# Splitting side work into small pieces inside each group, and making M beside tile 0

### What does this kernel compute?

```python
qn = q / (np.linalg.norm(q, axis=1, keepdims=True) + 1e-06)
kn = k / (np.linalg.norm(k, axis=1, keepdims=True) + 1e-06)
s = kn.transpose(0, 2, 1) @ qn / tau            # 256 x 256 for each batch
a = exp(s - s.max(-1)); a /= a.sum(-1) + 1e-09
x = (v @ a).reshape(12032, 256)                 # q, k, v: (2, 6016, 256)
h = x @ w_in                                    # w_in: 256 x 2048
g = maximum(h, 0) + alpha * minimum(h, 0)       # alpha: one for each of the 2048 columns
y = g @ w_out                                   # w_out: 2048 x 256
```

### What does the change do?

- In the head only M pairs 0 and 1 are made before group 0. Pairs 2 and 3 are made inside group 0, pairs 4 to 7 in groups 2 to 5, from slices of `w_in` loaded for them, and split one group later. The first `w_out` parts and two of the six late squares and sums are done before these two pairs.
- In every group the new token operands for the next tile are split early in the group, between the first and second X copies on ScalarE and after the first block's slope on VectorE, one or two at a time. The last is split in group 6 where it was in group 7 (tile 0: group 7 as before, at its start where it was at its end).
- The token load for the tile after the next is issued two groups before the end of a tile.
- For the second batch, M is made behind `down(G - 1, 1)`, with four slices in flight where there were two, and split in the next group. The softmax steps begin one group later and their pieces are placed elsewhere within a group.
- The sums of tile 0's late rows and the `w_out` splits are spread over more groups. On VectorE the lo split of a group's last block comes behind the next group's first add.

In `M_AT`, 0 and 1 name the batch. `square_late`, `add_late` and `load_exp` hold instructions that stood inline before.

```diff
+    M_FIRST = 4
+    SLICES = 4
...
-        M_AT = {M_TILE * JP + jp + 1: jp for jp in range(JP)}
-        SOFT = SOFT_TILE * JP
+        M_AT = {jp - 2: (0, jp) for jp in range(M_FIRST, JP)}
+        M_AT.update({M_TILE * JP + jp + 1: (1, jp) for jp in range(JP)})
+        M_SPLIT = {G + 1: what for G, what in M_AT.items()}
+        SOFT = SOFT_TILE * JP + 1
         SUMS_G, ROOT_G, BROADCAST_G, SCALE_G, EXP_G, MOVE_G = (SOFT + n for n in range(6))
...
-        LATE_AT = {0: LATE_SUBS[0:3], 1: LATE_SUBS[3:6]}
-        W_OUT_AT = {2 * n - 1: n for n in range(1, FJ // 4)}
-        V_ACT = {0: (B11,), 1: (B22,), 2: (T1,), 3: (T3,), 4: (T2, B21), 6: (T4,)}
-        V_DVE = {1: (B11, "T1"), 2: (B22, "T3"), 3: (T1, "T2"), 4: (T3,), 5: (T2, B21, "T4"), 7: (T4,)}
-        V_ACT_FIRST = {2: (B11, B22), 3: (T1,), 4: (T3,), 5: (T2, B21), 6: (T4,)}
-        V_DVE_FIRST = {2: (B11, "T1"), 3: (B22, "T3"), 4: (T1, "T2"), 5: (T3, T2, B21, "T4"), 7: (T4,)}
+        LATE_STEPS = (3, LATE - 1)
+        LATE_AT = {0: LATE_SUBS[2:4], 1: LATE_SUBS[4:5], 2: LATE_SUBS[5:6]}
+        W_AT = {G: (2 * G + 2, 2 * G + 3) for G in range(1, JP - 1)}
+        V_ACT = {0: (B11,), 1: (B22,), 2: (T1,), 3: (T3,), 4: (T2,), 5: (B21,), 6: (T4,)}
+        V_DVE = {0: (B11, "T1"), 1: (B22, "T3"), 2: (T1, "T2"), 3: (T3,), 4: (T2,), 5: (B21, "T4"), 6: (T4,)}
+        V_ACT_FIRST = {2: (B11,), 3: (B22,), 4: (T1,), 5: (T3, T2), 6: (B21,), 7: (T4,)}
+        V_DVE_FIRST = {2: (B11, "T1"), 3: (B22, "T3"), 4: (T1, "T2"), 5: (T3, T2), 6: (B21, "T4"), 7: (T4,)}
...
+            sp.wait_ge(at_ready, 1)
+            for jp in range(M_FIRST, JP):
+                load_slice(jp)
+            for n in range(2, FJ // 4):
+                sp.wait_ge(w_lo_ready, 4 * (n - 1))
+                load_w_out(n)
+            sp.wait_ge(m_done, JP)
+            for n in range(PAIR_RING):
+                load_pair(n)
+            load_v(2)
+            for T in range(1, ALL):
+                store(T - 1, 0)
+                store(T - 1, 1)
                 for n in range(JP):
                     G = T * JP + n
+                    if n == JP - 2 and T + 2 < ALL:
+                        load_v(T + 2)
...
                         sp.wait_ge(at_ready, 2)
-                        load_slice(0)
-                        load_slice(1)
-                    if G in M_AT and M_AT[G] + 2 < JP:
-                        sp.wait_ge(m_done, JP + M_AT[G] + 1)
-                        load_slice(M_AT[G] + 2)
-                if T + 2 < ALL:
-                    load_v(T + 2)
+                        for jp in range(SLICES):
+                            load_slice(jp)
+                    if G in M_AT and M_AT[G][1] + SLICES < JP:
+                        sp.wait_ge(m_done, JP + M_AT[G][1] + 1)
+                        load_slice(M_AT[G][1] + SLICES)
...
-            late_blocks(0, 2)
-            channel_sums(0)
-            late_blocks(2, 5)
+                if i == len(PIECES) - 2:
+                    channel_sums(0)
+            late_blocks(0, 3)
             broadcast_rq(0)
-            late_blocks(5, 9)
+            late_blocks(3, 7)
             transpose_probs(0)
-            late_blocks(9, LATE)
+            late_blocks(7, 8)
             pe.wait_ge(at_ready, 1)
             pe.wait_ge(w_in_loaded, 16)
-            for jp in range(JP):
-                if jp >= len(m_ps):
-                    pe.wait_ge(m_out, jp - len(m_ps) + 1)
-                make_m(m_ps[jp % len(m_ps)], w_raw[:, :, jp * 2 * P:(jp + 1) * 2 * P])
+            for jp in range(2):
+                make_m(m_ps[jp], w_raw[:, :, jp * 2 * P:(jp + 1) * 2 * P])
+            late_blocks(8, LATE)
...
                 up(T, jp, Z, S1, T1, True).then_inc(z_done, 1)
                 if G > 0:
                     down(G - 1, 0)
+                else:
+                    make_m(m_ps[2], w_raw[:, :, 2 * 2 * P:3 * 2 * P])
                 pe.wait_ge(x_copied, 4 * G + 1)
                 up(T, jp, X, S2, T2, False).then_inc(x_done, 1)
+                if G > 0:
+                    down(G - 1, 1)
+                else:
+                    make_m(m_ps[3], w_raw[:, :, 3 * 2 * P:4 * 2 * P])
                 if G in M_AT:
                     pe.wait_ge(c11_done, G + 1)
-                    pe.wait_ge(slice_loaded[M_AT[G] % 2], 16 * (M_AT[G] // 2 + 1))
-                    make_m(Y, w_slice[:, M_AT[G] % 2, :, :])
+                    b, made = M_AT[G]
+                    pe.wait_ge(slice_loaded[made % SLICES], 16 * (made // SLICES + b * JP // SLICES))
+                    make_m(Y, w_slice[:, made % SLICES, :, :])
...
                 if G == MOVE_G:
                     pe.wait_ge(c11_done, G + 1)
                     transpose_probs(1)
-                if G > 0:
-                    down(G - 1, 1)
                 pe.wait_ge(x_copied, 4 * G + 2)
                 up(T, jp, X, S3, T3, False).then_inc(x_done, 1)
...
+            split_v_hi(0, T2)
             take_root(0)
+            load_exp()
+            split_v_hi(0, B21)
             copy_rq(0)
+            split_v_hi(0, T4)
             exponentials(0)
             copy_at(0)
+            act.wait_ge(sigma_ready, 1)
+            for j in range(4):
+                split_w_hi(j)
+            square_late(*LATE_SUBS[0])
+            square_late(*LATE_SUBS[1])
             act.wait_ge(row_inv_ready, 1)
-            take_m(0, 0)
-            for jp in range(JP):
-                if jp + 1 < JP:
-                    take_m(0, jp + 1)
+            for jp in range(2):
+                take_m(0, jp)
                 split_m_hi(0, jp)
-            act.wait_ge(sigma_ready, 1)
-            split_w_hi(0)
             for G in range(GROUPS):
                 T, jp = G // JP, G % JP
                 take_x(G, 0, 0)
+                if jp == 1 and T > 0:
+                    take_y(T - 1, 1)
                 if G > 0:
                     split_g_hi(G - 1, 3)
-                if jp == 1 and T > 0:
-                    take_y(T - 1, 1)
-                take_x(G, 1, 3)
+                if G == 0:
+                    square_late(*LATE_AT[G][0])
                 if G == ROOT_G:
                     take_root(1)
+                if G == EXP_G:
+                    exponentials(1)
+                if G in M_SPLIT:
+                    split_m_hi(*M_SPLIT[G])
+                if T + 1 < ALL:
+                    for op in (V_ACT_FIRST if T == 0 else V_ACT).get(jp, ()):
+                        if T == 0:
+                            act.wait_ge(acc1_done, op // 2 + 1)
+                        split_v_hi(T + 1, op)
+                take_x(G, 1, 3)
+                if G == 0:
+                    take_m(0, 2)
+                if G == 1:
+                    split_m_hi(0, 3)
+                for sub in LATE_AT.get(G, ())[G == 0:]:
+                    square_late(*sub)
                 if G == BROADCAST_G:
                     copy_rq(1)
...
                 if G == MOVE_G:
                     copy_at(1)
                 if G in M_AT:
-                    take_m(1, M_AT[G])
+                    take_m(*M_AT[G])
                 take_x(G, 2, 1)
                 split_g_hi(G, 0)
+                if G == 0:
+                    split_m_hi(0, 2)
                 take_x(G, 3, 2)
+                if G == 0:
+                    take_m(0, 3)
                 split_g_hi(G, 1)
                 split_g_hi(G, 2)
                 if jp == 0 and T > 0:
                     take_y(T - 1, 0)
-                if G in M_AT:
-                    split_m_hi(1, M_AT[G])
-                if G in W_OUT_AT:
-                    split_w_hi(W_OUT_AT[G])
...
+                if G == SUMS_G:
+                    nc.scalar.activation(warm[:, :], ones[:, 0:1], ACT.Sqrt)
+                if G == ROOT_G:
+                    load_exp()
+                for j in W_AT.get(G, ()):
+                    split_w_hi(j)
...
-                if T + 1 < ALL:
-                    for op in (V_ACT_FIRST if T == 0 else V_ACT).get(jp, ()):
-                        if T == 0 and op == B11:
-                            act.wait_ge(acc1_done, len(LATE_SUBS))
-                        split_v_hi(T + 1, op)
...
+            split_v_lo(0, T2)
             clamp_sums(0)
             invert_norms(0)
+            split_v_lo(0, B21)
+            mix_v(0, "T4")
             scale_scores(0)
+            split_v_lo(0, T4)
             invert_row_sums(0)
-            mix_m(0, 0)
-            for jp in range(JP):
-                if jp + 1 < JP:
-                    mix_m(0, jp + 1)
+            dve.wait_ge(sigma_ready, 1)
+            for j in range(4):
+                split_w_lo(j)
+            add_late(*LATE_SUBS[0])
+            add_late(*LATE_SUBS[1])
+            for jp in range(2):
+                mix_m(0, jp)
                 split_m_lo(0, jp)
-            dve.wait_ge(sigma_ready, 1)
-            split_w_lo(0)
-            added = 0
             for G in range(GROUPS):
                 T, jp = G // JP, G % JP
-                if G > 0:
```

(134 more changed lines are left out.)

38 lines of the change are left out of this document (14 added, 24 removed).

### What did one profiled run look like?

The page is one execution under the profiler, slowest core; times in us unless marked ns, Lnnn a source line. Parts: engine busy times, 40 slices in busy tenths (PEclk is TensorE's granted clock), DMA queues, the critical chain, the costliest instruction groups (busy, mean ns, idle before and its releaser), DMA issues.

```text
span 1211.3 us, 13465 instructions
## 1 busy us (share of the span) xinstructions
PE 1126.4 (93%) x4876; PEld 928.4 (77%) x4876; DVE 871.9 (72%) x1365; ACT 630.5 (52%) x1033; POOL 3.1 (0%) x10
## 2 busy tenths in 40 slices
PE   8968989999999999999877799999999999999998
PEld 7856768887887887787766678788788788788797
DVE  5767886875875886786556568768778678687666
ACT  5555555554554653654534355455465455555554
POOL 1000000000000000000000000000000000000000
PEclk9988999999998999999978899999999999999999
DMA  9702002112112000001100010010100100100000
GB/s 372 305 1 68 1 1 97 43 49 93 51 52 70 35 1 31 35 18 35 52 11 16 12 63 1 1 70 1 35 35 1 35 35 1 66 1 1 35 1 31
DMA packets 18771, 56.45 MB, mean 47 GB/s; under 512 B 1808, under 2 KB 5904, under 8 KB 16784
## 3 DMA queue, kind: packets, MB, share of 16 engines
q1 hardware_dynamic: 18704, 55.59, 12.7%
HBM read 43.26 MB, written 12.32 MB: 46 GB/s over the span
## 4 chain that ended last, share of the span: by engine, by line
PE 72%; DVE 17%; ACT 6%; issue 3%; DMA 2%; SPq 0%; ACTq 0%; DVEq 0%
PE y_ps L406 34%; PE x_ps L386 18%; PE z_ps L386 8%; PE p_ps L386 5%; DVE h L775 4%; DVE g_lo L782 4%; DVE h L767 4%; PE s_ps L336 3%; ACT h L572 2%; PE p_ps L378 2%; DMA v_stage<-v_t 2%; DVE acc L797 1%; DVE v_lo L680 1%; DVE m_lo L760 1%; ACT y_stage L593 1%
## 5 line engine op out<-in xcount | busy, mean ns | idle before, releaser
L572 ACT ACTIVATE h<-x_ps,sigma 128x512 f32<-128x512 f32 (+1 forms) x384 | 261.6, 681 | 402.0 <-PE x_ps L386 352.5
L406 PE MATMUL y_ps<-g_hi,w_hi 128*128 128x512 f32 (+1 forms) x768 | 303.1, 395 | 1.8 <-ACT y_stage L593 1.8
L406 PE MATMUL y_ps<-g_lo,w_hi 128*128 128x512 f32 (+1 forms) x768 | 298.7, 389 | 0.0
L406 PE MATMUL y_ps<-g_hi,w_lo 128*128 128x512 f32 (+1 forms) x768 | 298.2, 388 | 0.0
L782 DVE TENSOR_TENSOR g_lo<-h,g_hi 128x512 fp32r<-128x512 f32 (+1 forms) x384 | 250.8, 675 | 62.4 <-ACT g_hi L582 62.4
L767 DVE SCALAR_TENSOR_TENSOR h<-z_ps,sigma,h 128x512 f32<-128x512 f32 (+1 forms) x192 | 141.9, 739 | 204.5 <-ACT h L572 203.5
L775 DVE SCALAR_TENSOR_TENSOR h<-h,alpha_sb 128x512 f32<-128x512 f32 (+1 forms) x384 | 274.4, 736 | 3.4
L582 ACT CAST g_hi<-h 128x512 fp32r<-128x512 f32 (+1 forms) x384 | 233.8, 609 | 77.6 <-DVE h L775 68.1
L386 PE MATMUL x_ps<-v_hi,m_hi 128*128 128x512 f32 (+1 forms) x384 | 153.7, 400 | 33.0 <-ACT h L572 32.9
L406 PEld LDWEIGHTS y_ps<-g_hi,w_hi 128*128 128x128 f32 x768 | 147.1, 192 | 34.6 <-DVE g_lo L782 5.3
L406 PEld LDWEIGHTS y_ps<-g_lo,w_hi 128*128 128x128 f32 x768 | 146.3, 191 | 27.3
(11 more groups left out here) (90 smaller groups left out, 855.3 us busy)
## 6 DMA issues: line engine op xcount, KB each, us to landing
stage<-qk SPq DMA_DIRECT2D x11, 1024.0 KB, 14.7
v_stage<-v_t SPq DMA_DIRECT2D x20, 512.0 KB, 4.6
y_t<-y_stage SPq DMA_DIRECT2D x20, 512.0 KB, 2.8
pair<-qk SPq DMA_DIRECT2D x18, 512.0 KB, 3.6
late<-qk SPq DMA_DIRECT2D x2, 1024.0 KB, 14.1
w_raw<-w_in SPq DMA_DIRECT2D x1, 2048.0 KB, 21.1
y_stage<-w_out SPq DMA_DIRECT2D x4, 512.0 KB, 4.7
pair<-w_in SPq DMA_DIRECT2D x8, 256.0 KB, 2.8
```

The source lines that it names most:

```text
L406: product = nc.tensor.matmul(y_ps[t][oc][:, 0:H], w_part[:, j, ws], g_part[:, k, 0:H], start=jp == 0 and k < 2 and w_part is w_hi and g_pa ...
L572: nc.scalar.mul(h[:, k, 0:H], X[:, 0:H], sigma[:, j:j + 1]).then_inc(x_copied, 1)
```

### How long did it take before?

| quantity | before |
|---|---|
| time, median of 3 | 1212.21 us |
| the profiled execution's time | 1213.03 us |
| its span | 1211.3 us |
| TensorE (PE) busy | 1126.4 us (93%) |
| VectorE (DVE) busy | 871.9 us (72%) |
| ScalarE (ACT) busy | 630.5 us (52%) |
| mean granted TensorE clock | 0.968 |
| chain that ended last | PE 72%, DVE 17%, ACT 6%, issue 3%, DMA 2% |

### What was expected?

TensorE was taken to bound the kernel wherever it is not left waiting; gains of 30 (tile starts), 12 (head), 24 (second batch's M) and 6 us (clock elsewhere) sum to 72 us, so 1140 us, between 1115 and 1168 us.

### Did it help?

Run time went down by 8.5%.

The kernel after takes 1107.46 us in the median of four runs (1105.71 to 1109.05), the kernel before, run in turn with it, 1210.09 us (1205.29 to 1214.49). The ratio is 0.9152, with a 95% interval of 0.911 to 0.9195.

A forecast was written before the change was run, and what follows sets the result against it.

The forecast's parts named there:

- the waits named at tile starts: At tile starts, TensorE's 32.4 us in 11 waits for the next tile's last lo split would go: 30 us gained.
- the clock outside the head and tile 5: Elsewhere in the kernel, the clock was to give back some 6 us.
- the discount on tile 5: Second batch's M, 600 to 715 us: 24 us taken from 22.6 us idle, less about 3, and 17 of lost clock.
- head and tile 0: First X copy at about 71 us, 17 us sooner, with six pairs of M returning into tile 0: net gain 12 us.
- the charge for tile 0: Six pairs of M return into tile 0: about 10 us of TensorE, partly in idle gaps, and more VectorE work.
- The risk that was named: Small pieces inside the X copy chain lose 1 us in each of 96 groups: about 1236 us; slower by over 1%: 0.03.

### Why was the prediction right in direction and too small in size?

**The main cause.** The kernel became 8.5% faster (1107.46 against 1210.09 us) because work beside the chain of products no longer makes TensorE wait. With the same 4876 products its idle time fell by 69.4 us, and since the clock then stayed at its upper level (0.998 in place of 0.968 in the mean), its busy time fell by 37.7 us. The work had stood at the ends of groups on ScalarE and VectorE, ahead of the next group's first X copy (ScalarE's copy out of the PSUM bank of the X products) or the next tile's first product. The largest part is the token operands: with their table, load and places alone put back the kernel took 1168.97 us, with M's mixing and splitting alone 1120.21 us. With these two, M's place on TensorE and VectorE's order put back, tile 5 took 128.65 us (before 128.99, after 86.36 us), the other tiles from tile 1 on were within 1.5 us of before, and the kernel took 1195.76 us, about 1% under the kernel before.

**What bounds the kernel: right.** The prediction held that TensorE bounds it wherever it isn't left waiting. In four tiles of the kernel after, TensorE is busy for 327.23 of 327.23 us.

**The step that failed: the size of what comes back with the waits.** The mechanism was right, idle time and the lower clock that goes with it, and so was the term for the waits named at tile starts. Too small were the clock outside the head and tile 5 (6 us taken, about 20 came) and the discount on tile 5 (24 us taken, 37 came). With each tile start counted once, the 107.1 us between the two traces fall to the four terms of the sum so:

| term | forecast, us | in the traces, us |
|---|---|---|
| waits at the eleven tile starts | 30 | 32.4 |
| head and tile 0 | 12 | 17.6 |
| tile 5 without its tile start | 24 | 37.0 |
| the clock, and what else changed, in the other tiles | 6 | 20.1 |

**Tile starts: right in size, half right in reason.** The prediction took 30 us for the 32.4 us that TensorE waited for the next tile's last token split. All those waits are gone. The reason it gave, that the split comes a group earlier, was only half of the matter. With the split left in group 7 but put early in it, the kernel took 1106.75 us; with the splits left at the ends of groups but by the new table, which has the last a group earlier, 1120.39 us, and no tile start waited either. Each of the two takes the waits away; the place within the group gives about 13 us more. Longer waits for X copies are a third of that: TensorE's idle time grew by 4.6 us with the splits at the ends of groups, its busy time by 9.7 us at the same clock, and what makes up the latter was not traced.

**The clock elsewhere: 6 us where about 20 came.** For this term the prediction gave no rows. The tiles other than 0, 5 and 11 became shorter by 44.5 us (22.9 + 7.7 + 13.9), of which 24.2 us are tile starts. The rest is 15.7 us of shorter busy time for the same products, 10.2 us of it in tiles 1 to 4 (clock 0.97 to 0.98, now 1.00), and 4.6 us of other waits.

**Head and tile 0: right for the copy, the charge for tile 0 too high by the traces.** It put the first X copy at 71 us (69.00 us measured, 88.36 before), 17 us sooner, and charged 5 us for the six pairs of M that return into tile 0, net 12 us. Tile 1 starts 20.2 us sooner (161.50 against 181.66 us), 2.6 us of which are the wait at its start; so 17.6 of the copy's 19.4 us were kept. Tile 0 had 21.5 us of idle time on TensorE (106.54 - 85.07), 11.5 us of them in one wait for the first X copy, and a clock of 0.90; now it has 4.2 us (94.30 - 90.10) and 0.98. Six pairs of M at 1.89 us are 11.3 us, and the busy time rose by 5.0 us only. This was read from two traces, and no kernel put the head back alone. In the ten profiled executions with the new head the first product of tile 0 started between 67.0 and 71.0 us, and the times show less: with the four parts from tile 1 on put back the kernel was 12.1 us under the kernel before (7 to 16 us by the interval). So whether the net 12 us were too few stays open.

**Tile 5: 24 us where 37 came.** The prediction saw 22.6 us of idle time and 17 us of lost clock in a window from 600 to 715 us, counted 3 us of it as a tile start, and took 24 of the other 36.6 us. That tile start was in truth the longest of the eleven, 5.6 us. Tile 5 as a whole (566.18 to 695.17 us) had 25.0 us of idle time, 19.4 us without this wait, and its products took 104.01 us where they take 86.36 now: 17.6 us of clock. All of both came back, 37.0 us beside the tile start. The discount took a part of the idle time and of the clock as if some of each would stay; the two had one source and went together.

**Why tile 5 was so long.** Its parts don't add. Put back alone, M's splitting cost 10.1 us in tile 5, the token operands 6.3 us, M's place ahead of the `down` products 0.1 us: 16.5 us together. The first two at once cost 23.8 us, with M's place 36.3 us, with VectorE's order 42.3 us. In the group looked at, the delays stand one behind the other: ScalarE waited 2.15 us for VectorE's mixing of M, split M and a token operand, and copied X 3.8 us after its product had begun, where 0.8 us are enough now. The clock falls with the delays: the tile had 8.2 us of idle time and a clock of 1.00 with M's splitting alone put back, 17.9 us and 0.96 with the tokens as well, 22.1 us and 0.89 with M's place too. VectorE's old order cost tile 5 1.3 us with M's place as in the kernel after, and 6.0 us with it as before. It isn't shown to be a loss for the whole kernel: with the token operands and M's splitting put back, the old order was faster (1175.06 against 1188.64 us), and with the new places it was not tried.

**The risk that was named: it didn't come.** The pieces put between the X copies could have cost 1 us in each of 96 groups. TensorE's waits for X copies are 3.6 us in all, where they were 32.9 us.

### What carries over to other kernels?

Where one engine should never stop, look for work of the others that stands, in program order, ahead of the instruction it waits for next, and move it behind that instruction in small pieces; how large a piece may be was not tested here. Value such a move by the whole idle time of the stretch and, where its clock is below full, by the products' extra time at the lower clock on top: 69.4 and 37.7 us here. Count every wait once, and at its own length. Undo parts in combination as well as alone; one that was worth 0.1 us by itself was worth 12.5 us when two others were missing.

### What did the runs show of the hardware that was not expected?

- The clock fell with no long wait of TensorE: in the 123.4 us of tile 5 of the kernel before that lie ahead of its last wait (5.6 us), no single wait was longer than 2.8 us, and the clock was 0.86. A row of 13 short waits, 19.4 us in all, went with it.
- With M's splitting alone put back tile 5 still had 8.2 us of idle time in 96.44 us, and its clock was 1.00: the tile grew by 10.1 us, so the idle time cost itself and little more.
- Eight products of M took 3.78 us where the clock was low and 1.89 us where it was high.
